# A Fourier transform with two dense layers: asking for the odd tables without waiting, and moving the weights' Nyquist rows

## What was changed

The second and third odd table are no longer asked for when the one before has landed: the three wait for the fifth weight chunk, the third x tile and the sixth weight chunk (`w_in[0]` at 32, `x_in[2]` at 16, `w_in[1]` at 32). GpSimd's wait for the third table before the even tables goes. SyncE writes the weights' Nyquist rows only when the last even table has landed.

```diff
         sp.wait_ge(wt_lo, 2 * WCH)
+        sp.wait_ge(ev_in[2 * M - 1], 16)
         for i, t in enumerate((wsh, wsl)):
             sp.dma_start(nyq_w[i:i + 1, :], t[P - 1:P, :].bitcast(F32)).then_inc(wn_out, 16)
...
-        for m, done in enumerate((x_in[2], odd_in[0], odd_in[1])):
-            pool.wait_ge(done, 16)
+        for m, (done, count) in enumerate(((w_in[0], 32), (x_in[2], 16), (w_in[1], 32))):
+            pool.wait_ge(done, count)
             pool.dma_start(todd[:, m, :, :, :].rearrange("p c s n -> p (c s n)"), todd_in[m]).then_inc(odd_in[m], 16)
-        pool.wait_ge(odd_in[2], 16)
         pool.wait_ge(w_done, 2 * WCH)
```

## The computation

```python
def reference(x, moe_w_gate, moe_w_val, moe_w_out, moe2_w_in, moe2_w_out):   # x: 2 x 3008 x 256, fp32
    X = np.fft.fft(np.fft.fft(x, axis=1), axis=2).real    # over the sequence, then over the features
    x = X.reshape(6016, 256)
    gate = 1.0 / (1.0 + np.exp(-(x @ moe_w_gate)))        # 256 x 1536
    x = gate * (x @ moe_w_val) @ moe_w_out                # 256 x 1536, 1536 x 256
    h = x @ moe2_w_in                                     # 256 x 2048
    return h * np.cos(h) @ moe2_w_out                     # 2048 x 256
```

## Baseline

| | us |
|---|---|
| time, median of 3 (lowest to highest) | 957.41 (956.0 to 959.38) |
| the profiled execution's own time | 957.07 |
| its span in the profile | 955.3 |
| TensorE (PE) busy | 943.1 (99% of the span) |
| VectorE (DVE) busy | 741.7 (78%) |
| GpSimd (POOL) busy | 650.5 (68%) |
| ScalarE (ACT) busy | 592.2 (62%) |
| chain that ended last: PE | 95% |
| chain that ended last: DMA | 3% |
| issue to landing of one `todd` table (752 KB), median | 6.6 |
| issue to landing of one x tile (1032 KB), median | 8.9 |

### One profiled run, no edit

One profiled execution on the slowest core, in us unless ns is written; L12 is line 12 of the kernel. 1 busy time (PEld: TensorE's weight loads), 2 busy tenths in 40 slices (PEclk: granted clock), 3 DMA queues, 4 the chain that ended last, 5 costly groups with the idle time before them and its releaser, 6 DMA issues.

```text
span 955.3 us, 14346 instructions
## 1 busy us (share of the span) xinstructions
PE 943.1 (99%) x4144; PEld 771.6 (81%) x4144; DVE 741.7 (78%) x1156; ACT 592.2 (62%) x1085; POOL 650.5 (68%) x526
## 2 busy tenths in 40 slices
PE   9799999999999999999999999999999999999998
PEld 5678888888888888888888888888888888888886
DVE  6689988888888888999666776676676667677666
ACT  5366454555445454555777777777767767776765
POOL 2128779888888898789576666756666675665452
PEclk9899999999999999999999999999999999999999
DMA  9721111111211210302800100110020011001001
GB/s 370 225 64 33 34 44 45 51 76 44 82 43 44 82 68 9 146 22 84 310 1 1 66 23 1 43 44 1 1 86 1 1 44 44 1 1 44 1 1 44
DMA packets 23937, 55.53 MB, mean 58 GB/s; under 512 B 7838, under 2 KB 14762, under 8 KB 23114
## 3 DMA queue, kind: packets, MB, share of 16 engines
q1 hardware_dynamic: 22780, 51.10, 14.8%
q0 software_dynamic: 960, 3.54, 1.1%
q10 hardware_dynamic: 144, 0.26, 0.1%
HBM read 34.66 MB, written 20.24 MB: 57 GB/s over the span
## 4 chain that ended last, share of the span: by engine, by line
PE 95%; DMA 3%; issue 1%; DVE 1%; POOL 0%; ACT 0%; DVEq 0%; SPq 0%; POOLq 0%; ACTq 0%
PE bank L1261 24%; PE bank L1201 20%; PE bank L1281 9%; PE bank L1283 9%; PE bank L1282 9%; PE bank L1237 7%; PE bank L1238 7%; PE bank L1239 7%; DMA todd<-todd_d 1%; DMA xin<-xq 1%; PE bank L1145 1%; PE bank L1075 0%; PE bank L1170 0%; DMA tev<-tev_d 0%; PE bank L1119 0%
## 5 line engine op out<-in xcount | busy, mean ns | idle before, releaser
L452 POOL TENSOR_TENSOR gl<-gv,gh 128x502 fp32r<-128x502 f32 x189 | 242.1, 1292 | 182.9 <-ACT gh L714 182.9
L434 POOL TENSOR_TENSOR al<-act_,ah 128x502 fp32r<-128x502 f32 x144 | 189.5, 1337 | 4.8 <-ACT ah L620 4.7
L989 DVE TENSOR_TENSOR gv<-sn,bank 128x502 f32<-128x502 f32 x192 | 129.8, 676 | 50.8 <-ACT sn L706 48.5
L714 ACT ACTIVATE gh<-gv 128x502 fp32r<-128x502 f32 x192 | 118.5, 617 | 81.5 <-DVE gv L989 81.3
L981 DVE SCALAR_TENSOR_TENSOR rem<-rnd,bank 128x502 f32<-128x502 int32 x192 | 125.4, 673 | 55.5 <-ACT rnd L699 55.2
L620 ACT ACTIVATE ah<-act_ 128x502 fp32r<-128x502 f32 x144 | 89.4, 625 | 108.0 <-PE bank L1239 47.0
L429 POOL TENSOR_TENSOR act_<-gate,val 128x502 f32<-128x502 f32 x72 | 113.2, 1572 | 63.3 <-DVE val L925 57.6
L706 ACT ACTIVATE sn<-rem 128x502 f32<-128x502 f32 x192 | 119.0, 620 | 51.8 <-DVE rem L981 51.8
L1281 PE MATMUL bank<-gh,wo 128*128 128x502 f32 x380 | 148.5, 391 | 0.1
L1283 PE MATMUL bank<-gh,wo 128*128 128x502 f32 x380 | 148.1, 390 | 0.0
L1282 PE MATMUL bank<-gl,wo 128*128 128x502 f32 x380 | 148.0, 389 | 0.0
(11 more groups left out here) (145 smaller groups left out, 1652.5 us busy)
## 6 DMA issues: line engine op xcount, KB each, us to landing
xin<-xq SPq DMA_DIRECT2D x6, 1032.0 KB, 8.9
x_d<-xr SPq DMA_DIRECT2D x6, 1004.0 KB, 3.8
xr<-x_d SPq DMA_DIRECT2D x6, 1004.0 KB, 4.8
out<-yo SPq DMA_DIRECT2D x10, 502.0 KB, 2.8
wo_d<-wot SPq DMA_DIRECT2D x8, 512.0 KB, 2.6
wo<-wo_d SPq DMA_DIRECT2D x8, 512.0 KB, 4.8
w_d<-w2t SPq DMA_DIRECT2D x4, 896.0 KB, 4.7
w2b<-w_d SPq DMA_DIRECT2D x8, 448.0 KB, 6.4
```

The lines of the kernel that those rows point to most:

```text
L434: nc.gpsimd.tensor_tensor(al[:, f % 2, s, :], act_[:, s, :], ah[:, f % 2, s, :].bitcast(F32), ALU.subtract).then_inc(a_lo, 1)
L452: nc.gpsimd.tensor_tensor(gl[:, e, :], gv[:, e, :], gh[:, e, :].bitcast(F32), ALU.subtract).then_inc(g_lo, 1)
L989: nc.vector.tensor_tensor(gv[:, e, :], sn[:, e % 2, :], bank_of(q, (C11, C12, C22, CHAIN)[e]), ALU.mult).then_inc(gvs, 1)
```

## A guess before measuring

TensorE, busy 99% of the span, was taken to bound the kernel. Waits of 6.5 us and 1.7 us of half-speed cost gave a ceiling of 8.2; 8.2 - 1 - 1, about 6 us, gave 951.4 us, range 948.3 to 955.8.

## Measured

New time over old: 0.9901, so faster.

The changed kernel takes 947.98 us, the median of four runs (947.05 to 948.23); the kernel before, run beside it, 956.84 us. The ratio is 0.9901, with a 95% interval from 0.9881 to 0.9922: 8.9 us are gone.

The account below looks back on a forecast made before the run.

Parts of the forecast that it names:

- The tables were there before TensorE wanted them: In the transform, the three odd tables, asked for at about 12, 19 and 20 us, land before TensorE needs them.
- three terms of the sum: In the transform: half-speed work gaining 1.7 us, a delayed third x tile costing about 1, VectorE's waits costing about 1.
- The half-speed work: TensorE from 30 to 50 us: 3.4 us of work at half speed would cost 1.7 us less at full clock.
- A later third x tile: Before the weights' split: a table ahead of the third x tile delays it about 1 us and holds TensorE as much.
- VectorE, becoming the one that is waited for: Behind the odd products, wanted 8 us earlier: VectorE becomes the one waited for, taking back about 1 us.
- The Nyquist rows had room: Moved behind the even tables, the Nyquist rows land by about 49 us, and VectorE asks for them later.

## Review

### Why the prediction fell short

The main cause of the outcome is that the three odd tables travel together instead of in a row, so TensorE starts on the even parts at 34.87 instead of 43.67 us. With the tables' half of the change alone the kernel took 948.0 us, all of the gain; with the row kept but started earlier, and the Nyquist rows moved, it took 954.21 us; with the Nyquist rows moved alone, 955.83 us, where the kernel before took 957.07 us. The prediction had this mechanism and the direction, and forecast 951.4 us; the measured 947.98 us lies 0.3 us below its range. The tables were there before TensorE wanted them, as forecast, though it wanted them at 27.38, 30.46 and 32.72 us and not at about 30, 32 and 34. What failed are the sizes of three terms of the sum, the first and the third above all.

**The half-speed work was put at 1.7 us; it was 2.9 us.** The step was: a granted clock of 0.83 over 20 us is 6.7 us at half speed, of which 3.3 us were idle, so 3.4 us of work ran at half speed. The idle time had no place in that. Single microseconds of the kernel before show it (columns: busy us of PE, PEld, DVE, ACT, POOL, then granted clock, DMA share, GB/s):

```profile
35.00:36.00 1.00, 1.00 (x9) 1.00 (x8) 0.24 (x1) 0.00 (x0) 0.00 (x0) 0.50 0.87 277
...
37.00:38.00 1.00, 0.00 (x0) 0.00 (x0) 0.00 (x0) 0.00 (x0) 0.00 (x0) 1.00 0.87 101
...
41.00:42.00 1.00, 1.00 (x5) 1.00 (x5) 0.00 (x0) 0.44 (x1) 1.00 (x3) 0.50 0.82 6
```

The idle microsecond reads 1.00, and the busy ones around it 0.50, the lower of the two levels. The average of 0.83 had already counted most of the idle time as full speed, so nearly all of the 6.7 us was work. From the first odd tile's start to the first even product TensorE took 16.87 us before (26.80 to 43.67) and 7.49 us after (27.38 to 34.87). Of the 9.38 us between them 6.51 are the waits; the other 2.87 are what the work at half speed cost. The Trainium skill states in "TensorE: Matmul & The Clock Gate", Part 1, that the throttled state is the default and that activity releases it. The trace agrees in that the clock falls around waits: products behind the 2.96 us wait fell to 0.50 within about a microsecond, and with the waits gone the stretch reads 1.00.

This half-speed work was no cause of its own. With spare matmuls in the two waits the kernel before kept its clock at 1.00 and still took 956.48 us, against 957.07 us without them (ratio 0.998 to 1.0004), since the even tables landed as late as ever. It came back only because the tables came early.

**A later third x tile was to take back 1 us; 0.6 us was taken back, and not by the tables.** The step was that a table asked for at about 12 us delays the third x tile, and with it the weights' split that TensorE needs. The first odd tile starts 0.58 us later than before, and a wait of 0.70 us at 21.54 us has the place and about the size that was forecast. But the first table is asked for only at 17.07 us, and VectorE's first x tile was late already, 10.18 instead of 9.34 us. VectorE then came to the third x tile without a wait, at 19.06 instead of 18.41 us, and its split of the weights ended at 21.43 us, just before TensorE went on. Where the first table was asked for at 16.30 us, with the row kept, the first x tile was folded at 9.46 us and the third at 18.28 us, with no loss against 18.41 us before. (TensorE's first odd tile came 0.46 us late there too, at 27.26 us, but its first turn of the weights had taken 15.0 instead of 14.5 us, and that loss was there before 8 us.) Why the first x tile came later in the two kernels with all three tables asked for early (10.18 and 9.89 us) stays open.

**VectorE, becoming the one that is waited for, was to take back 1 us; it took back nothing.** VectorE after the change:

```profile
35.22 0.68 DVE L797 TENSOR_TENSOR gg<-tt 128x512 f32<-128x512 f32 x1
35.82 1.91 DVE L828 TENSOR_TENSOR fbuf<-bank,fbuf 128x376 f32<-128x376 f32 x4
...
45.43 0.69 DVE L809 TENSOR_TENSOR xol<-gg,xoh 128x512 fp32r<-128x512 f32 x1
```

It is no longer idle before L828, where it waited 6.90 us before, and it runs 6.3 us earlier there while TensorE's even products run 8.8 us earlier. The missing 2.5 us came out of its slack: behind L828 it had still waited 0.87, 0.80 and 0.35 us before, and these waits are gone. The last x tile's low half is there at 46.12 us (45.43 + 0.69), and TensorE's first product of that tile starts at 46.42 us: VectorE was 0.30 us from being waited for. That VectorE waited was read rightly; how far behind TensorE it may fall was not followed to the product that needs it.

So the sum was 9.4 - 0.6 = 8.8 us, where 8.2 - 1 - 1 had been reckoned. The Nyquist rows had room, though at other times than forecast: they were to land by about 49 us with VectorE asking later, and VectorE adds them up at 47.89 us without waiting, some 2.4 us after they landed (40.33 + 5.2). Moving them brings nothing on top of the early tables. With the odd tables still in a row it brings 1.2 us (955.83 against 957.07 us).

### What to carry to other kernels

Follow a row of requests that wait for each other to its last consumer: the price is the time of that consumer, and the time that an engine loses at a lower clock behind those waits comes back only when the row is broken. A granted clock averaged over a stretch may count idle time as full speed, so take the half-speed work from short stretches in which the engine is busy. An engine that would become the next limit takes nothing back until its slack against the very product that needs it is used up.

### What the runs showed of the hardware that was not expected

The end of a transfer can hang on one DMA engine. With the Nyquist rows moved alone, the DMA moved 24 GB/s at a share of 0.06 from 38 to 39 us, one engine of sixteen; fifteen engines had ended their part of the third table by 37.61 us, the last ended at 39.31 us, and TensorE went on at 39.92 us. In the kernel before it was the same: fifteen by 38.13 us, the last at 39.21 us. The Trainium skill states in "DMA: Bandwidth & Descriptors", "Why a DMA increments its semaphore by 16 and not by 1", that the engines of one transfer finish independently and only the full count means that all has landed; the trace agrees with it.

Why one engine was late no experiment shows, but the packets point to a load of instructions. A packet of 16 KB on the instruction queue ran from 35.78 to 37.04 us in the run with the Nyquist rows moved alone, within the third table's transfer, and from 34.47 to 35.86 us in the kernel before. With the spare matmuls it ran earlier, from 30.80 to 31.73 us, within the second table's transfer: there the second table has the late engine (33.78 us, the other fifteen by 32.81), and the third has none (all between 38.14 and 38.91).

Three tables at once were dearer each and cheaper together: 9.1 to 10.1 us instead of 6.1 to 7.5 us each, while the DMA moved 407 GB/s in all from 20 to 30 us, where it had moved 331 GB/s with the tables in a row.
